# Row weights moved from the experts' probabilities to their outputs, and two transfers moved to GpSimd's DMA queue

## The chip, the core and the metric

The kernel runs on one core of one Trainium2 chip. A core has engines that run in parallel, each taking its own instructions in order: TensorE (PE, matrix products into the accumulator memory PSUM), VectorE (DVE), ScalarE (ACT), GpSimd (POOL) and SyncE (SP). They wait for one another by semaphores. A DMA is issued by an instruction of some engine; while that engine waits for something, the DMAs behind the wait are not issued. The metric is device time in microseconds (us), lower is better. Time before: 808.7 us, median of 3 runs (806.05 to 811.82).

## What is computed

For each of 4 batches (768 tokens, model width 384 = 8 heads of 48) three layers run in a row.

1. A linear attention with a complex decay per token and channel: `S = a*S + k v^T`, `y = q S`, where `a` is scaled to a magnitude of at most 0.999. It is done in 6 chunks of 128 tokens.
2. A gated MLP: `h = relu(x w_in)`, `h * sigmoid(conv3(h))`, times `w_out`.
3. Four attention experts, causal, head width 64, with gates: the two largest of 4 logits per token are kept and normalised.

```
logits = x @ w_gate ; w = softmax over the 2 largest
for e in 0..3:
    a  = exp(scale * q_e k_e^T - rowmax) ; a /= a.sum(-1) + 1e-9
    out += w_e[token] * (a @ v_e) @ wo_e
```

The weight `w_e / rowsum` belongs to a token (a row of `a`), so it may stand at the probabilities or at the product `a @ v_e`.

## The kernel before

Work is written out by hand: each engine has one list of calls, and `main(b)` of each holds one batch. Work of the next batches is spliced in as fill. A batch has these stages, named as in the rest of the text (b counts from 0):

- **Scan**: 6 chunks c. PE does `scores`, `transpose_k`, `rotate`, `outputs`, `gain`; DVE masks the scores and keeps the state (`state_step` reads the decays `gcol`); ACT copies `k` (`copy_k`) and the result (`copy_x`). The q and k of a chunk come by `load_heads(b, c)` into one of three slots, so chunk 3 takes the slot of chunk 0.
- **MLP**, then **projections** of q, k, v for the experts, both on PE.
- **Expert loop**: 12 slots t = three pairs of query tiles times four experts; in a slot one long and one short query tile ("sides" 0 and 1) are worked on. PE `expert_scores(t+2)`, DVE `row_max`, ACT `probs` (exponential, with the row sum into `zsum`), DVE `row_sums` and `scale_probs` (every probability times 1/sum times gate), PE `transpose_probs`, ACT `copy_probs`, PE `expert_out`; after each pair ACT `copy_o`, PE `final` (times `wo`), ACT `copy_out`, and a store to HBM.
- **Boundary**: what is left of the last pair beside the first chunk of the next batch's scan.

Preparation of the next batches has three units u of two chunks each. ACT and DVE make the gates of batch b+2 (`squares`, `gate_sumsq`, `magnitude`, then `ln`, `guess`, `norm`, `write_w`; the square root and the logarithm need different ACT tables, and each change is a table load, `exp_tables` being one) and DVE makes q and k of batch b+1 (`inverse`, `scale_qk`, `qk_product`), which `store_unit` writes to HBM and `load_heads` fetches back. `decay` writes `gp`, and `move_decay` takes it to HBM and back into `gcol`, in two steps with a wait between.

All DMAs are on SP's queue, in this order around the end of a batch: `load_heads(b+1, 2)`, `load_a(b+2, 1)`, `store_out(b, 0)`, `store_out(b, 1)`, `move_decay(b+1)`, `store_unit(b+1, 2)`, `load_a(b+2, 2)`, `store_out(b, 2)`, a wait until all outputs of the batch have landed (line 516) and an increment that frees the output buffer (line 517), and then `load_heads(b+1, 3)`. In ACT's list, unit 2 of batch b+2 is prepared inside the scan of batch b+1 (for b+1 = 1 and 2): `squares` after chunk 1, `magnitude`, `exp_tables`, `ln`, `guess` after chunk 2, ahead of `copy_k` of chunk 4. `copy_out` of pair 1 waits until pair 0 has been stored.

Of the kernel before, what the change touches and what calls it, by code (L numbers as in the profile page):

```python
# [36 lines left out]
ALU = mybir.AluOpType  # L37
# [3 lines left out]
P = 128  # L41
# [45 lines left out]
def program(nc, a_in, qk_in, v_in, w_in, conv_w, w_out, w_q, w_k, w_vg, w_o, consts, out, g_dram, qk_dram):  # L87
    with ExitStack() as ctx:
# [49 lines left out]
        zsum = sb("zsum", [P, SLOTS, 2])  # L138
# [31 lines left out]
        mask_parts = attn[:, attn.shape[1] - 4 * P:]  # L170
        xT = heads[:, 0:KT * S].rearrange("p (k s) -> p k s", k=KT)
# [20 lines left out]

        def query_tile(t, side):

            pair = t // E
            return pair if side else NC - 1 - pair

        def expert(t, side):

            return (t % E) ^ side

# [75 lines left out]
        s_zz = sem("row_sum_steps")  # L279
        s_ps = sem("probs_scaled")  # L280
# [7 lines left out]
        s_ff = sem("out_buffers_free")  # L288
# [109 lines left out]
        def _(sp):  # L398
# [18 lines left out]
            def move_decay(b, u, c0, c1):  # L417

                n = decays(b, u)
                sp.wait_ge(s_gd, n)  # L420
                sp.dma_start(g_dram[:, c0:c1, :].rearrange("(i p) c r -> p i (c r)", p=P),
                             gp[:, :, c0:c1, :].rearrange("p i c r -> p i (c r)")).then_inc(s_gs, 16)
                sp.wait_ge(s_gs, 16 * n)
                for part in range(2):
                    sp.dma_start(gcol[part * D:(part + 1) * D, :, 2 * c0:2 * c1],
                                 g_dram[:, c0:c1, :].rearrange("(h d) c r -> d h (c r)", d=D)).then_inc(s_gl, 16)

# [20 lines left out]
            def store_out(b, pair):  # L448
                for side in range(2):
                    sp.wait_ge(s_fe[side], PAIRS * b + pair + 2)  # L450
                for side in (1, 0):
                    i = query_tile(pair * E, side)
                    sp.dma_start(out[bass.ds(b, 1), i * P:(i + 1) * P, :].rearrange("b p n -> (b p) n"),
                                 fin[:, side, :]).then_inc(s_out[side], 16)

            sp.sem_inc(s_ff, 1)
# [19 lines left out]
            move_decay(0, 0, 0, 1)  # L476
# [3 lines left out]
            move_decay(0, 1, 1, 3)  # L480

            def main(b):
                more = b + 1 < B
                load_heads(b, 3)
                if b == 0:
                    load_a(1, 1)
                    move_decay(0, 2, 3, 5)
                    store_unit(0, 2)
                    load_a(1, 2)
# [27 lines left out]
                sp.sem_inc(s_ff, 1)  # L517

            for b in range(B):
                main(b)  # L520


        @block.scalar
        def _(act):
# [57 lines left out]
            def relu(b, mt):  # L582
                if mt == 1:
                    act.wait_ge(s_ff, b + 1)
# [41 lines left out]
            def probs(b, t, side):  # L626
                if side == 0:
                    act.wait_ge(s_nm, 2 * SLOTS * b + 2 * t + 2)
                if t >= 2:
# [5 lines left out]
                                     accum_out=zsum[:, t, side:side + 1]).then_inc(s_e, 1)  # L635
# [7 lines left out]

            def copy_o(b, pair, side):

                act.wait_ge(s_o[side], SLOTS // 2 * b + 2 * pair + 2)
# [11 lines left out]
            def main(b):  # L658
                more = b + 1 < B
                for c in range(NC):  # L660
                    if c + 1 < GAINS:
                        copy_k(b, c + 1)
                    if b and more and c < UNITS - 1:
# [59 lines left out]
                gates(b)  # L723
# [11 lines left out]
                for t in range(SLOTS):  # L735
                    copy_probs(b, t)
                    for side in range(2):
                        if t + 2 < SLOTS:
                            probs(b, t + 2, side)
                    if t >= E and t % E < 2:  # L740
# [52 lines left out]
        def _(dve):  # L793
# [259 lines left out]
            def row_sums(b, t):  # L1053

                z = zsum[:, t, :]
                dve.wait_ge(s_e, 2 * SLOTS * b + 2 * t + 2)
                dve.tensor_scalar(z, z, 1e-9, None, ALU.add).then_inc(s_zz, 1)
                dve.wait_ge(s_zz, 2 * (SLOTS * b + t) + 1)
                dve.reciprocal(z, z).then_inc(s_zz, 1)

            def scale_probs(b, t, side):
                i, e = query_tile(t, side), expert(t, side)
                dve.wait_ge(s_zz, 2 * (SLOTS * b + t) + 2)
                row = prob[side][:, t % 2, 0:keys(t, side)]
                dve.tensor_scalar(row, row, zsum[:, t, side:side + 1], gate[:, i, e:e + 1],
                                  ALU.mult, ALU.mult).then_inc(s_ps, 1)

            def main(b):
# [6 lines left out]
                for c in range(0 if b else 2, NC):  # L1075
# [7 lines left out]
                    if b and more and c == 2:  # L1083
                        gate_sumsq(b + 1, UNITS - 1)
# [37 lines left out]
                expert_gates(b)  # L1122
                if more:
                    inverse(b + 1, 0)
                expert_gates2(b)
                if more:
                    w_sumsq(b + 1, 2)
                    scale_qk(b + 1, 0)
                for side in range(2):
                    row_max(b, 0, side)  # L1130
                if more:
# [483 lines left out]
```

## Time and profile before

| | |
|---|---|
| median of 3 runs | 808.7 us |
| profiled execution, first to last instruction | 808.9 us |
| busy: PE, DVE, ACT, POOL | 688.4 (85%), 613.9 (76%), 396.5 (49%), 0.2 us |
| DMA packets' time, share of 16 engines' span, SP's queue | 30.0% |
| the chain that ended last: PE, DVE, DMA, ACT | 46%, 33%, 10%, 5% |

The profile gives no other time for the profiled execution than its span. Busy time is the time in which an engine had an instruction running. The granted clock is TensorE's: 1.00 is 2.4 GHz, and a value below it means that a part of the stretch ran at 1.2 GHz. The share of busy time is a mean over stages with different limits, so the rows below are read by stage.

### The profile page before, as it was taken

Reading aid. Unit: us, or ns where it says so; the run is one execution under the profiler, and the core shown is the slowest. Engines: PE = TensorE matmul, PEld = TensorE weight load, DVE = VectorE, ACT = ScalarE, POOL = GpSimd, SP = SyncE. Lnnn points to the kernel's source line nnn. Section 1 sums busy time; section 2 is a strip of 40 time slices with the busy share of each in tenths; the row PEclk is TensorE's granted clock in tenths of the full one; section 3 lists DMA queues with packets and bytes.
Section 4 is the critical chain, followed back from the end, with each engine's and each line's share of the span. In section 5 each row is a group of like instructions: output and inputs, shape, how many; then the busy total and the mean of one; then the engine's idle time right before and its main releaser. Section 6 shows DMA issues by size and latency. Waiting matters only on the chain.

```text
span 808.9 us, 13053 instructions
## 1 busy us (share of the span) xinstructions
PE 688.4 (85%) x5160; PEld 515.6 (64%) x5160; DVE 613.9 (76%) x1234; ACT 396.5 (49%) x723; POOL 0.2 (0%) x4
## 2 busy tenths in 40 slices
PE   0025737999999988999999898999999999999998
PEld 0024636876656676876656677876657788776575
DVE  4999996899888756799988766799888765541463
ACT  6503055533757644533757653533766424333465
POOL 0000000000000000000000000000000000000000
PEclk9999577999999987999999998999999999999999
DMA  8384452410028461410018561410026540000001
GB/s 326 163 233 118 119 143 55 156 40 0 1 72 226 135 177 41 156 40 1 0 59 228 150 173 41 158 39 1 0 79 184 152 112 10 0 1 1 0 22 40
DMA packets 95837, 73.84 MB, mean 91 GB/s; under 512 B 10912, under 2 KB 87968, under 8 KB 95136
## 3 DMA queue, kind: packets, MB, share of 16 engines
q1 hardware_dynamic: 95776, 73.01, 30.0%
q8 instruction: 41, 0.67, 0.4%
q14 instruction: 20, 0.16, 0.1%
HBM read 49.34 MB, written 23.65 MB: 90 GB/s over the span
## 4 chain that ended last, share of the span: by engine, by line
PE 46%; DVE 33%; DMA 10%; ACT 5%; issue 3%; SPq 3%; DVEq 0%; ACTq 0%
PE wide L1371 6%; DVE cv L1010 5%; PE wide L1342 5%; PE wide L1390 4%; PE wide L1267 4%; PE wide L1332 4%; DVE m L839 3%; DMA out_dram<-h 3%; PE wide L1425 3%; PE wide L1366 3%; DMA heads_dram<-araw 3%; PE bank L1441 2%; PE wide L1279 2%; DMA heads<-heads_dram 2%; DVE heads L1014 2%
## 5 line engine op out<-in xcount | busy, mean ns | idle before, releaser
L1332 PE MATMUL wide<-x_hi_lo,win_hi 128*128 128x384 f32 x384 | 109.0, 353 | 1.5 <-DVE x_hi_lo L972 1.5
L1342 PE MATMUL wide<-heads,wout 128*128 128x384 f32 x256 | 89.6, 493 | 5.8 <-DVE heads L1014 5.8
L1267 PE MATMUL wide<-heads 96*128 96x128 f32 x384 | 58.9, 317 | 26.0 <-DMA heads<-heads_dram 26.0
L1010 DVE SCALAR_TENSOR_TENSOR cv<-h,wconv,cv 128x768 f32<-128x768 f32 x64 | 64.8, 1013 | 12.9 <-ACT cv L595 11.1
L1267 PEld LDWEIGHTS wide<-heads 96*128 96x128 f32 x384 | 54.7, 226 | 31.0 <-DMA heads<-heads_dram 27.5
L1050 DVE TENSOR_REDUCE nmax<-wide 128x1 f32<-128x768 f32 (+2 forms) x96 | 55.2, 616 | 24.7 <-PE wide L1399 24.6
L1332 PEld LDWEIGHTS wide<-x_hi_lo,win_hi 128*128 128x128 f32 x384 | 69.9, 188 | 6.1 <-issue 3.4
L1342 PEld LDWEIGHTS wide<-heads,wout 128*128 128x128 f32 x256 | 46.9, 189 | 37.7 <-DVE heads L1014 11.7
L1254 PE MATMUL wide<-ident,heads 96*128 96x96 f32 x160 | 20.6, 284 | 55.9 <-DMA heads<-heads_dram 55.9
L1390 PE MATMUL wide<-attn 64*128 64x512 f32 (+3 forms) x256 | 65.0, 482 | 2.3 <-ACT attn L618 2.3
L590 ACT ACTIVATE h<-wide 128x384 f32<-128x384 f32 x64 | 29.8, 491 | 71.4 <-DVE heads L1014 40.2
L1332 PE MATMUL wide<-x_hi_lo,win_lo 128*128 128x384 f32 x192 | 64.6, 336 | 0.0
L642 ACT ACTIVATE xs<-wide 128x896 f32<-128x896 f32 x48 | 44.0, 917 | 41.8 <-PE wide L1425 41.8
L963 DVE TENSOR_TENSOR attn<-wide,cmask 128x512 f32<-128x512 f32 x48 | 32.4, 688 | 29.7 <-PE wide L1267 25.3
L1254 PEld LDWEIGHTS wide<-ident,heads 96*128 96x128 f32 x160 | 18.5, 167 | 56.4 <-issue 56.4
L600 ACT ACTIVATE cv<-cv 128x768 f32<-128x768 f32 x32 | 27.0, 843 | 49.9 <-DVE cv L1010 49.7
L1014 DVE TENSOR_TENSOR heads<-h,cv 128x768 f32<-128x768 f32 x32 | 30.5, 954 | 26.2 <-ACT cv L600 26.2
L1279 PE MATMUL wide<-v,cv 128*96 128x48 f32 x320 | 37.2, 278 | 14.7 <-ACT cv L572 14.7
L1441 PE MATMUL bank<-xs,attn 128*64 128x128 f32 x672 | 46.4, 279 | 2.5 <-ACT h L656 2.3
L1279 PEld LDWEIGHTS wide<-v,cv 128*96 128x96 f32 x320 | 34.7, 193 | 19.0 <-issue 19.0
L1342 PE MATMUL bank<-heads,wout 128*128 128x384 f32 x128 | 46.5, 486 | 0.0
L1441 PEld LDWEIGHTS bank<-xs,attn 128*64 128x64 f32 x672 | 35.8, 136 | 15.9 <-ACT xs L642 8.1
(138 smaller groups left out, 1389.4 us busy)
## 6 DMA issues: line engine op xcount, KB each, us to landing
heads<-heads_dram SPq DMA_DIRECT2D x96, 192.0 KB, 3.6
araw<-a_in SPq DMA_DIRECT2D x12, 768.0 KB, 6.6
araw<-qk_in SPq DMA_DIRECT2D x12, 768.0 KB, 6.7
heads_dram<-m SPq DMA_DIRECT2D x24, 384.0 KB, 2.8
heads_dram<-araw SPq DMA_DIRECT2D x24, 384.0 KB, 3.2
v<-v_in SPq DMA_DIRECT2D x4, 1536.0 KB, 6.8
out_dram<-h SPq DMA_DIRECT2D x24, 192.0 KB, 4.2
wout<-w_out_t SPq DMA_DIRECT2D x1, 1536.0 KB, 12.0
```

The source lines that it names most:

```text
L642: nc.scalar.activation(probT[:, t % PROBT, :], wide[2][:, 0:KEYS], ACT.Copy).then_inc(s_pc, 1)
L1010: STT(cb, hb[:, tap:tap + S], wconv[:, mt, tap:tap + 1], cb, ALU.mult, ALU.add).then_inc(s_c, 1)
L1014: TT(hgate(mt), h[:, mt % 2, 1:S + 1], cv[:, mt % 2, :], ALU.mult).then_inc(s_hg, 1)
L1050: dve.tensor_reduce(nmax[:, t, side:side + 1], slot_scores(t, side), AXX, ALU.max, negate=True).then_inc(s_nm, 1)
L1254: last = nc.tensor.transpose(low[part][:, hh * 2 * D:(hh + 1) * 2 * D], k_of(c, 4 * part + hh), ident[0:2 * D, 0:2 * D])
L1267: last = MM(low[2 + quad][:, hh * P:(hh + 1) * P], k_of(c, hd), q_of(c, hd), start=True, stop=True)
L1279: last = MM(b5[0:2 * D, hd * D:(hd + 1) * D], ktok[:, c % 2, hd * 2 * D:(hd + 1) * 2 * D], values(v[:, c], hd), start=True, stop=True)
L1332: last = MM(low[u % 2][:, 0:NT], w[:, k, mt * P:(mt + 1) * P], xs[:, k, n * NT:(n + 1) * NT], start=(k == 0 and part == 0), stop=(k == KT ...
L1342: last = MM(mlp_bank[u][:, 0:NT], wout[:, mt, k * P:(k + 1) * P], hgate(mt)[:, n * NT:(n + 1) * NT], start=(mt == 0), stop=(mt == MT - 1))
L1371: last = MM(bank_u[:, 0:NT], w[:, k, i * P:(i + 1) * P], xT[:, k, n * NT:(n + 1) * NT], start=(k == 0), stop=(k == KT - 1))
L1390: MM(slot_scores(t, side)[:, lo:hi], qT[rows, e // 2, i * P:(i + 1) * P], kT[rows, e // 2, lo:hi], start=True, stop=hi != keys(t, side))
L1441: last = MM(out_bank[side][rows, o:o + P], vx[:, j, e * HD:(e + 1) * HD], probT[:, (t + r) % PROBT, span(t, side)][:, j * P:(j + 1) * P], ...
```

## The change

Four things, in one diff.

1. `row_sums` and `scale_probs` go. The probabilities stay unscaled. After a pair's four slots DVE makes `(1/(sum+1e-9)) * gate` for the 2 x 4 columns (`row_weights`); ACT repeats each column 64 times into a 128 x 512 tile (`repeat_weights`); PE turns it round by two 128 x 128 transposes a side into the unused half of the output bank (`spread`); `copy_o` waits for that, and DVE multiplies the copied output by it (`weigh_out`) before `final`.
2. `move_decay` and `store_out` go from SP's list to a new list of GpSimd; the wait for the landed outputs goes from SP to ACT's `relu(b, 1)`, and to the end of GpSimd's list.
3. DVE's work for batch b+1 is regrouped (`prepare`): all products of unit 2 and `decay` are made in slots 4 to 8, and no longer after the loop; `expert_gates` and `gates` come after the first `row_max`.
4. Unit 2 of batch b+2: `squares`, `gate_sumsq` and `magnitude` go to the end of the expert stage; in the scan only `ln` and `guess` are left, after the table load of chunk 0.

```diff
@@ SP
-                store_out(b, 0)
-                store_out(b, 1)
                 if more:
-                    move_decay(b + 1, UNITS - 1, 0, NC - 1)
                     store_unit(b + 1, UNITS - 1)
                 if b + 2 < B:
                     load_a(b + 2, UNITS - 1)
-                store_out(b, 2)
-                for r in range(2):
-                    sp.wait_ge(s_out[r], 16 * NC // 2 * (b + 1))
-                sp.sem_inc(s_ff, 1)
+        @block.gpsimd
...
+            for u, c0, c1 in ((0, 0, 1), (1, 1, 3), (2, 3, 5)):
+                move_decay(0, u, c0, c1)
+            for b in range(B):
+                store_out(b, 0)
+                store_out(b, 1)
+                if b + 1 < B:
+                    move_decay(b + 1, UNITS - 1, 0, NC - 1)
+                store_out(b, 2)
+            for side in range(2):
+                pool.wait_ge(s_out[side], 16 * PAIRS * B)
@@ ACT
+            def repeat_weights(b, pair):
+                n = PAIRS * b + pair
+                act.wait_ge(s_zz, 4 * n + 4)
+                if n:
+                    for side in range(2):
+                        act.wait_ge(s_sp[side], n)
+                nc.scalar.activation(wide_weights.rearrange("p (e d) -> p e d", d=HD),
+                                     zsum[:, pair].rearrange("p s e -> p (s e)").unsqueeze(2)
+                                     .broadcast_to([P, 2 * E, HD]), ACT.Copy).then_inc(s_zr, 1)
             def copy_o(b, pair, side):
-                act.wait_ge(s_o[side], SLOTS // 2 * b + 2 * pair + 2)
+                act.wait_ge(s_sp[side], PAIRS * b + pair + 1)
...
-                    if b and more and c < UNITS - 1:
+                    if b and more and c < UNITS:
...
-                    if b and more and c == 1:
-                        squares(b + 1, UNITS - 1)
-                    if b and more and c == 2:
-                        magnitude(b + 1, UNITS - 1)
-                        exp_tables()
-                        ln(b + 1, UNITS - 1)
-                        guess(b + 1, UNITS - 1)
...
                 for side in range(2):
                     copy_o(b, PAIRS - 1, side)
+                if b + 2 < B:
+                    squares(b + 2, UNITS - 1)
                 for side in range(2):
                     copy_out(b, PAIRS - 1, side)
+                if b + 2 < B:
+                    magnitude(b + 2, UNITS - 1)
@@ DVE
+            def row_weights(b, pair):
+                z, n = zsum[:, pair], 4 * (PAIRS * b + pair)
...
+                    TT(z[:, side], z[:, side], gate[:, i], ALU.mult).then_inc(s_zz, 1)
+            def weigh_out(b, pair, side):
+                n = PAIRS * b + pair + 1
+                dve.wait_ge(s_oe[side], n)
+                TT(oT[:, side, :], oT[:, side, :], spread_weights(side), ALU.mult).then_inc(s_os[side], 1)
...
                 for t in range(SLOTS):
                     for side in range(2):
                         if t + 2 < SLOTS:
                             row_max(b, t + 2, side)
-                    if t + 1 < SLOTS:
-                        row_sums(b, t + 1)
-                        for side in range(2):
-                            scale_probs(b, t + 1, side)
+                    if t == 1:
+                        expert_gates2(b)
+                    if t % E == E - 1:
+                        row_weights(b, t // E)
+                    if t > E and t % E in (1, 2):
+                        weigh_out(b, t // E - 1, t % E - 1)
                     if more:
+                        prepare(b + 1, t)
+                    if b + 2 < B and t in (9, 10):
+                        gate_sumsq(b + 2, t - 9)
+                for side in range(2):
+                    weigh_out(b, PAIRS - 1, side)
                 if b + 2 < B:
+                    gate_sumsq(b + 2, UNITS - 1)
@@ PE
+            def spread(b, pair, side):
+                pe.wait_ge(s_zr, PAIRS * b + pair + 1)
+                for r in range(E // 2):
+                    last = MM(spread_weights(side)[:, r * P:(r + 1) * P],
+                              wide_weights[:, (2 * side + r) * P:(2 * side + r + 1) * P],
+                              ident[:], start=True, stop=True, is_transpose=True)
+                last.then_inc(s_sp[side], 1)
             def final(b, pair, side):
-                pe.wait_ge(s_oe[side], PAIRS * b + pair + 1)
+                pe.wait_ge(s_os[side], PAIRS * b + pair + 1)
```

## Rows read from the trace of the kernel before

**Rows 1.** Windows: length, busy PE, PEld, DVE, ACT, POOL, clock, DMA share, GB/s.
```profile
234.38:274.27 39.89, 37.39 (x324) 26.38 (x323) 36.98 (x92) 28.79 (x62) 0.00 (x0) 1.00 0.62 173
...
282.62:328.69 46.07, 38.47 (x539) 32.46 (x537) 30.13 (x57) 19.41 (x30) 0.00 (x0) 0.85 0.37 100
...
417.35:457.86 40.51, 37.40 (x325) 26.38 (x323) 37.60 (x93) 28.79 (x62) 0.00 (x0) 1.00 0.61 171
...
466.20:509.31 43.11, 37.55 (x539) 31.33 (x537) 30.25 (x57) 19.42 (x30) 0.00 (x0) 0.88 0.35 92
...
598.01:635.93 37.92, 37.24 (x324) 26.34 (x322) 34.67 (x89) 26.14 (x60) 0.00 (x0) 1.00 0.51 146
...
644.28:677.59 33.31, 32.73 (x540) 27.60 (x538) 21.16 (x39) 8.30 (x19) 0.00 (x0) 1.00 0.30 85
...
763.56:801.09 37.53, 37.31 (x324) 26.33 (x322) 24.49 (x64) 26.03 (x60) 0.00 (x0) 1.00 0.06 22
801.09:808.90 7.81, 4.53 (x36) 2.95 (x36) 0.00 (x0) 1.75 (x4) 0.00 (x0) 1.00 0.15 54
```

**Rows 2.** PE's timeline, scan of batch 1: start, us, work, [idle before <- releaser].
```profile
287.65 0.86 PE L1318 MATMUL wide<-attn,v 128*32 128x128 f32 x24
...
299.08 3.79 PE L1267 MATMUL wide<-heads 96*128 96x128 f32 x16 [3.76 <-DMA heads<-heads_dram]
...
308.70 2.05 PE L1267 MATMUL wide<-heads 96*128 96x128 f32 x16
...
315.89 2.77 PE L1279 MATMUL wide<-v,cv 128*96 128x48 f32 x16 [3.26 <-ACT cv L572]
...
321.31 2.37 PE L1267 MATMUL wide<-heads 96*128 96x128 f32 x16
```

**Rows 3.** PE's timeline, the same work in the scan of batch 3.
```profile
656.91 2.05 PE L1267 MATMUL wide<-heads 96*128 96x128 f32 x16
...
663.72 2.05 PE L1267 MATMUL wide<-heads 96*128 96x128 f32 x16
```

**Rows 4.** PE's timeline, the scan of batch 2.
```profile
480.62 2.15 PE L1267 MATMUL wide<-heads 96*128 96x128 f32 x16 [1.72 <-DMA heads<-heads_dram]
```

**Rows 5.** SP's issue timeline, end of batch 0: start, us, line, transfer, count.
```profile
262.54 11.22 SPq L453 DMA_DIRECT2D out_dram<-h  x4
...
292.71 18.01 SPq L445 DMA_DIRECT2D heads<-heads_dram  x12
```

**Rows 6.** What SP's queue waited for, whole run: us in total, times, longest.
```profile
SPq L517 <- DMA out_dram<-h: 12.9, 4, 4.9
```

**Rows 7.** ACT's timeline: end of batch 0, then the scan of batch 1.
```profile
269.83 0.49 ACT L656 ACTIVATE h<-bank 128x384 f32<-128x384 f32 x1 [1.83 <-DMA out_dram<-h]
...
309.73 1.28 ACT L533 ACT_TABLE_LOAD   x1
```

**Rows 8.** Groups by line and shape: busy us, mean ns of one, idle before.
```profile
L1065 DVE TENSOR_SCALAR cv<-cv,zsum,gate 128x768 f32<-128x768 f32 x16 | 10.9, 679 | 0.6
...
L633 ACT ACTIVATE cv<-wide,nmax 128x512 f32<-128x512 f32 x16 | 10.9, 681 | 0.0
...
L981 DVE TENSOR_TENSOR attn<-wide,st 96x384 f32<-96x384 f32 x16 | 8.9, 554 | 19.4 <-PE wide L1279 19.3
```

**Rows 9.** PE's timeline in the expert loop of batch 3.
```profile
763.56 0.87 PE L1425 MATMUL wide<-ident,cv 128*128 128x128 f32 x6
```

**Rows 10.** DVE's timeline in the same loop.
```profile
782.54 1.16 DVE L1050 TENSOR_REDUCE nmax<-wide 128x1 f32<-128x512 f32 x2 [1.35 <-PE wide L1399]
```

**Rows 11.** DMA issues: engine, count, KB each, median us to landing.
```profile
heads<-heads_dram SPq DMA_DIRECT2D x96, 192.0 KB, 3.6
...
gcol<-decay_dram SPq DMA_DIRECT2D x6, 15.0 KB, 2.0
...
decay_dram<-gp SPq DMA_DIRECT2D x3, 15.0 KB, 3.0
```

**Rows 12.** DVE's timeline: first use of `gcol` in the scan of batch 1.
```profile
285.21 0.55 DVE L998 TENSOR_TENSOR attn<-attn,gcol 96x384 f32<-96x384 f32 x1
```

More of the change, by code:

```diff
@@ L191, in program, with spread_weights @@
         out_bank = [b6, b7]
+        def spread_weights(side):
+            return out_bank[side][:, 2 * P:4 * P]
         def query_tile(t, side):
@@ L202, in expert, with row_sum @@
             return (t % E) ^ side
+        def row_sum(t, side):
+            e = expert(t, side)
+            return zsum[:, t // E, side, e:e + 1]
         def keys(t, side):
@@ L415, in load_v @@
                              v_in[bass.ds(b, 1)].rearrange("b p n -> (b p) n")).then_inc(s_v, 16)
[L417 to L426, printed above, removed]
             def store_unit(b, u):
@@ L513, in main, with _, move_decay, store_out @@
                     load_a(b + 2, UNITS - 1)
-                store_out(b, 2)
-                for r in range(2):
-                    sp.wait_ge(s_out[r], 16 * NC // 2 * (b + 1))
-                sp.sem_inc(s_ff, 1)
             for b in range(B):
                 main(b)
+        @block.gpsimd
+        def _(pool):
+            def move_decay(b, u, c0, c1):
+                n = decays(b, u)
+                pool.wait_ge(s_gd, n)
+                pool.dma_start(g_dram[:, c0:c1, :].rearrange("(i p) c r -> p i (c r)", p=P),
+                             gp[:, :, c0:c1, :].rearrange("p i c r -> p i (c r)")).then_inc(s_gs, 16)
+                pool.wait_ge(s_gs, 16 * n)
+                for part in range(2):
+                    pool.dma_start(gcol[part * D:(part + 1) * D, :, 2 * c0:2 * c1],
+                                 g_dram[:, c0:c1, :].rearrange("(h d) c r -> d h (c r)", d=D)).then_inc(s_gl, 16)
+            def store_out(b, pair):
+                for side in range(2):
+                    pool.wait_ge(s_fe[side], PAIRS * b + pair + 2)
+                for side in (1, 0):
+                    i = query_tile(pair * E, side)
+                    pool.dma_start(out[bass.ds(b, 1), i * P:(i + 1) * P, :].rearrange("b p n -> (b p) n"),
+                                 fin[:, side, :]).then_inc(s_out[side], 16)
+            for u, c0, c1 in ((0, 0, 1), (1, 1, 3), (2, 3, 5)):
[8 more added lines that the diff above has]
+                pool.wait_ge(s_out[side], 16 * PAIRS * B)
         @block.scalar
@@ L582, in relu @@
             def relu(b, mt):
-                if mt == 1:
-                    act.wait_ge(s_ff, b + 1)
+                if mt == 1 and b:
+                    for side in range(2):
+                        act.wait_ge(s_out[side], 16 * PAIRS * b)
                 if mt >= 2:
@@ L1130, in main @@
                     row_max(b, 0, side)
+                expert_gates(b)
                 if more:
                     inverse(b + 1, 1)
-                row_sums(b, 0)
-                for side in range(2):
-                    scale_probs(b, 0, side)
-                if more:
-                    qk_products(b + 1, 0, 1)
+                    qk_product(b + 1, 0, 1, 1)
                 for side in range(2):
                     row_max(b, 1, side)
+                if more:
+                    qk_product(b + 1, 0, 1, 0)
                 for t in range(SLOTS):
@@ L1163, in main @@
[L1163 to L1171 removed]
+                    if t == 1:
+                        expert_gates2(b)
+                    if t % E == E - 1:
+                        row_weights(b, t // E)
@@ new lines, in main, with prepare @@
+                    if t > E and t % E in (1, 2):
+                        weigh_out(b, t // E - 1, t % E - 1)
+                    if more:
+                        prepare(b + 1, t)
+                    if b + 2 < B and t in (9, 10):
+                        gate_sumsq(b + 2, t - 9)
+                for side in range(2):
+                    weigh_out(b, PAIRS - 1, side)
+                if b + 2 < B:
+                    gate_sumsq(b + 2, UNITS - 1)
+            def prepare(b, t):
+                if t == 0:
+                    qk_products(b, 0, 0)
+                elif t == 1:
+                    scale_qk(b, 1)
+                elif t == 2:
+                    qk_products(b, 1, 1)
+                elif t == 3:
+                    qk_products(b, 1, 0)
+                elif t == 4:
+                    inverse(b, 2)
+                elif t == 5:
+                    scale_qk(b, 2)
+                elif t == 6:
+                    qk_products(b, 2, 1)
+                elif t == 7:
+                    qk_products(b, 2, 0)
+                elif t == 8:
+                    decay(b, UNITS - 1, 0, NC - 1)
@@ L1500, in main @@
                     expert_out(b, SLOTS // 2 - 1, side)
+                    spread(b, PAIRS - 1, side)
                 if more:
```

78 lines of the change are left out of this document (22 added, 56 removed).

## The prediction, made before the changed kernel was run

> **What bounds the kernel now.** I read the windows by stage first, because the page's 85% for PE is a mean. In the expert loops PE is busy 37.39, 37.40, 37.24 and 37.31 us, nearly the whole of 39.89, 40.51, 37.92 and 37.53 us [rows 1]. Batch 3 has no preparation for a later batch on DVE (24.49 us busy against 36.98 in batch 0) and its loop is hardly shorter than that of batch 2. So the loop is PE's, and all idle time that a lighter DVE could give back there is 2.5 + 3.1 + 0.7 + 0.2 = 6.5 us in the four batches.
>
> The scans show the opposite. PE has the same work in each (540 matrix instructions, give or take a record), but the scan takes 46.07 us in batch 1, 43.11 in batch 2 and 33.31 in batch 3, with a granted clock of 0.85, 0.88 and 1.00 [rows 1]. PE's timeline says where the 12.8 and 9.8 us go. In batch 1 it stands still for 3.76 us until chunk 3's q and k have come, and for 3.26 us until ACT has copied k [rows 2]. After each, the same 16 products take 3.79 or 2.37 us, against 2.05 in batch 3 [rows 2, 3]: after the idle time part of the work runs at the lower of the clock's two levels, 1.2 GHz. From where PE fell idle (299.08 - 3.76 = 295.32) to the scores of chunk 4 it is 13.38 us, against 6.81 in batch 3, so the first stall costs 6.6 us with its slow time; the next chunk takes 12.61 us (308.70 to 321.31), so the second costs 5.8 [rows 2, 3]. Batch 2 waits 1.72 us at the first place [rows 4]; taking 5.8 for the second and 0.6 left over, its first stall costs 3.4.
>
> **Why PE waits there.** SP issues in order. Its four stores of pairs 0 and 1 occupy it from 262.54 to 273.76 us, and the load of chunk 3 goes out at 292.71 [rows 5], though chunk 0's outputs, which free its slot, were done at 288.51 [rows 2]. Just ahead of it stands the wait for landed outputs: 12.9 us in all, 4.9 at the longest [rows 6]. The second stall is ACT's own order: at 309.73 a table load begins [rows 7], the square root, a second load, the logarithm and the exponential follow, and the k copy of chunk 4 stands behind them. A third wait lies at the loop's end: `copy_out` of pair 1 starts at 269.83 after waiting 1.83 us for pair 0's store [rows 7], which SP had issued late; PE's idle 2.5 and 3.1 us in the loops of batches 0 and 1, against 0.2 to 0.7 in the others, are mostly this.
>
> **Part by part.** The profile has one time for its execution, the span of 808.9 us; it is 0.2 above the median of 808.7, so the sum is made against 808.9.
>
> *Scan of batches 1 and 2: -20.6 us.* With stores and decays on another queue, SP stands waiting for chunk 0's outputs when they come. Four issues and 3.6 us to landing [rows 11] give about 5.5 us, inside the 6.8 us of a chunk; batch 3's loads, without other traffic, came in time, its row having no idle bracket [rows 3]. On ACT the `squares`, `magnitude` and both table loads leave the scan. I take batch 3's 33.3 us and add 1.0, because in batches 1 and 2 DVE also has `norm` and `write_w` (its busy time there is 30 us against 21, [rows 1]). PE needs a mask only a chunk later, so this mostly hides; if it does not, the next wait is PE for DVE's state. 46.1 - 34.3 = 11.8 and 43.1 - 34.3 = 8.8. Bounds: 22.6 if the fill costs nothing, 10.8 if only ACT's stall goes (5.8 and 5.8, less a little under 1).
>
> The Trainium skill, "DMA: Bandwidth & Descriptors", section "Issuing engines are not separate DMA queues", speaks against this: all queues end on the same 16 engines, and issuing from several "will only save the time on the sequencer". By that rule SP's share of the gain would be small, and the sum would be the second rival's below. I go by the rows, since what they show is not bandwidth (DMA share 0.37 in that scan, [rows 1]) but instructions standing behind a wait in order.
>
> What moves is 24 stores, 6 decay stores and 12 decay loads, 42 issues, off SP and onto GpSimd, whose list holds nothing else. The wait for landed outputs goes to ACT ahead of `relu(b, 1)` of the next batch, with ACT's MLP work behind it; a whole scan lies between it and the last store, so I cost it at zero.
>
> *Expert loops: +3.0 us.* Floor 37.3 us of PE. Added inside the loop are 8 transposes a batch (pairs 0 and 1); six like them take 0.87 us [rows 9], so 0.145 each with the end counted whole, 1.2 in all. `final` now waits for copy, then DVE's product. DVE has two maxima first (1.16, [rows 10]) and the product of 128 x 256: the nearest row, one operand in PSUM, has 384 columns in 0.554 us [rows 8], so between two thirds of that and all of it; I take 0.45, nearer to the former. PE meanwhile has seven transposes, 1.0 us, so the second `final` of pair 0 waits about 0.6. In batches 0 to 2 DVE's fuller slots (two maxima, two products, weights) make it late by an estimated 0.8 once more; nothing, if it keeps up. 37.3 + 1.2 + 0.6 = 39.1 for batch 3, 39.9 for the others: 0.0, -0.6, +2.0, +1.6. The removed scalings (at most 0.68 us each, 24 a batch, [rows 8]) are therefore worth little: DVE's time was not the bound. The third wait above is in these numbers. ACT gains 12 copies of 512 columns at about 0.68 [rows 8], one in four slots, and is busy 26 to 29 of 38 to 40 us [rows 1]; they are covered by PE, except for pair 2, whose copy comes while PE runs the first long product. The regrouped DVE work ends earlier; without PE's cover it would cost itself.
>
> *Boundaries: +1.8 us.* Four transposes each, 3 x 0.6. The mask of the next chunk 0 now stands behind two `weigh_out` and a `gate_sumsq` that waits for ACT's `squares`. I make it end as PE's last `final` ends, so I cost it at zero; bounds 0 and +1.5 each.
>
> *End of the kernel: +1.0 us.* Two transposes, a product and a semaphore more before the last `final`, some 0.5 beside the 7.81 us now [rows 1], and 0.5 for a store from GpSimd's queue. No row shows a DMA of that queue. From below it could be as fast as SP's (0); from above, I allow one more landing of the small decay transfer (2.0 us, [rows 11]).
>
> *Everything before batch 0's MLP: 0.* The decays leave SP's queue there too, but the loads behind them wait for DVE's products. Bounds -1 and +1.
>
> Sum: -20.6 + 3.0 + 1.8 + 1.0 = -14.8, so 794.1 us.
>
> **Rivals.**
> *1. GpSimd's queue is late (slower).* `move_decay` now follows two pairs of stores in GpSimd's list and has two dependent steps, 3.0 and 2.0 us to landing on SP [rows 11], about 6.5 with the issues. The pair-1 stores of batch 0 ended on SP at 273.76 [rows 5] and DVE used `gcol` at 285.21 [rows 12]: 11.5 us, so there are 5 to spare. If each of five issues (two stores, one store and two loads of decays) takes 3 us more on GpSimd, `gcol` is 10 us late at three boundaries, and DVE, with masks and state behind that wait, stands as long, PE with it: 794 + 30 = 824 us before any slow clock. It decides from 1 us more an issue on; from 2.5 us (7.6 late, three times) the kernel is over 1% slower. For it: the trace has no DMA of GpSimd. Against: the transfers are few and small.
> The Trainium skill, "SBUF — State Buffer", section "SBUF: two separate sides", has a mechanism for it: descriptors of a GpSimd DMA cannot be written while DVE runs an instruction in a two-port mode, and it gives 620 ns grown to 3100. No run here shows that yet.
>
> *2. The queue was not the cause (no change).* Chunk 3's load would be late anyway, by the store of q and k or by traffic, and pair 1's stall stays. Then 6.6 + 3.4 and twice 2.4 come back: 794.1 + 14.8 = 808.9. Against it: the load went out 4.2 us after its slot was free.
>
> *3. The new chain bounds the loop.* Copy, product, `final` wait at every pair and side, not at one or two: six waits of about 0.6 to 1 us, some 3 more in each batch, 12 in all: 806. For it: PE has no slack. Against: the calls are spaced by a slot.
>
> **Chances.** Forecast 0.70; rival 1 0.13; rival 2 0.09; rival 3 0.08. The forecast's own range is 786 (scan gain at its bound, no new waits, no loss at the end) to 802 (boundary waits of 1.5 and 2 us a batch more in the loops). The stated range, 784 to 806, adds the rivals' near side. A measurement of this kernel tells about 1% from no change. Faster by over 1% (under 800.6): nearly all of the forecast, 0.69; within 1%: rivals 2, 3 and the forecast's edge, 0.17; slower: rival 1, with a little for what I do not see, 0.14.
>
> **What would show it.** Right: scans of 34 to 35 us in batches 1 and 2 at a clock near 1.00, no idle bracket at chunk 3's scores or behind the k copy of chunk 4; loops of 39 to 40 us; the load of chunk 3 issued within half a microsecond of the release of its slot. Wrong: DVE's `state_step` of chunk 0 waiting for `gcol`; `copy_out` waiting for stores; PE's `final` idle before most pairs; or scans still above 38 us.

## The result and the profile after

The changed kernel took 802.6 us (median of 12 runs, 801.3 to 807.9) against 809.7 us (12 runs, 804.8 to 814.1) for the kernel before: ratio 0.992, 95% interval 0.9895 to 0.9944. It is faster by 7.1 us, inside the range, but by a little less than half of the 14.8 us forecast. The profiled spans are 802.5 and 808.9 us. Slower executions of a kernel (more than 1.5% above its fastest) are left out of the ratios here, and the profiles of e9 and e10 below are of such executions, so their scans are not read.

Windows by stage of the changed kernel, columns as in [rows 1]: for batches 0 to 2 the expert loop, the boundary and the next scan, and last the loop of batch 3 together with the end.

```profile
235.68:275.55 39.87, 39.21 (x332) 27.30 (x331) 30.48 (x71) 29.96 (x65) 2.38 (x5) 1.00 0.76 212
275.55:284.61 9.06, 9.06 (x82) 7.37 (x81) 2.82 (x5) 6.92 (x11) 1.87 (x3) 1.00 0.39 123
284.61:319.62 35.01, 33.12 (x540) 27.81 (x538) 29.95 (x59) 15.35 (x27) 1.13 (x2) 0.99 0.29 81
408.82:448.69 39.87, 39.21 (x332) 27.31 (x331) 30.47 (x71) 29.96 (x65) 2.32 (x5) 1.00 0.77 219
...
457.75:492.36 34.61, 32.73 (x539) 27.59 (x537) 29.52 (x58) 15.35 (x27) 1.13 (x2) 1.00 0.30 82
581.02:620.89 39.87, 39.21 (x332) 27.31 (x331) 28.64 (x69) 27.43 (x63) 2.66 (x5) 1.00 0.61 174
...
749.23:802.48 53.25, 44.52 (x372) 30.62 (x370) 16.16 (x43) 29.60 (x68) 3.22 (x6) 0.98 0.07 23
```

Against [rows 1]: the scans of batches 1 and 2 fell from 46.07 and 43.11 to 35.01 and 34.61 us, at a clock of 0.99 and 1.00 in place of 0.85 and 0.88. PE now fills 39.21 of 39.87 us of the loops of batches 0 to 2; batch 2's loop grew from 37.92. The boundary was 8.35 us and is 9.06. What had been 37.53 + 7.81 us behind batch 3's projections is 53.25.

Three timelines of the changed kernel: SP's issue of chunk 3's load in the scan of batch 1, PE at the end of chunk 0's outputs and at the one bracket (idle time ahead of an instruction, with its releaser) left in that scan, and the end of the kernel.

```profile
290.61 15.46 SPq L444 DMA_DIRECT2D heads<-heads_dram  x12
```
```profile
289.64 0.86 PE L1350 MATMUL wide<-attn,v 128*32 128x128 f32 x24
...
317.33 0.43 PE L1350 MATMUL bank<-attn,v 128*32 128x128 f32 x8 [1.89 <-DVE x_hi_lo L997]
```
```profile
794.65 0.49 ACT L681 ACTIVATE h<-bank 128x384 f32<-128x384 f32 x1 [0.80 <-PE bank L1491]
795.70 1.07 POOL L521 DMA_DIRECT2D out_dram<-h  x2 [7.11 <-ACT h L681]
```

The last output copy of the kernel before, whose program ended at 808.90:

```profile
805.65 0.49 ACT L656 ACTIVATE h<-bank 128x384 f32<-128x384 f32 x1 [0.80 <-PE bank L1449]
```

Chunk 0's outputs end at 290.50 and SP issues at 290.61; before, 4.2 us lay between. The brackets at chunk 3's scores and behind the k copy of chunk 4 [rows 2] are gone. At the end, the last copy is done at 795.14, both stores are issued by 796.77, and the program ends at 802.48: 7.3 us behind the copy. Before, it ended 2.8 us behind the copy.

What issuing costs on GpSimd, by groups of transfers (busy us, mean ns of one | idle before):

```profile
L521 POOL DMA_DIRECT2D out_dram<-h x24 | 13.1, 551 | 656.0 <-ACT h L681 656.0
L513 POOL DMA_DIRECT2D gcol<-decay_dram x12 | 7.7, 649 | 17.7 <-DMA decay_dram<-gp 17.7
L509 POOL DMA_DIRECT2D decay_dram<-gp x6 | 4.7, 775 | 97.2 <-DVEq L934 97.2
```

### The profile page after: what moved, and what is told of

It reads as the page before. It is cut to its first block, busy times and chain, and to the rows that moved or that the text cites. A ratio compares the mean times of both kernels' runs of the same rounds, so it can differ in the third digit from the quotient of the medians.

```text
span 802.5 us, 13041 instructions
## 1 busy us (share of the span) xinstructions
PE 688.6 (86%) x5208; PEld 513.3 (64%) x5208; DVE 571.1 (71%) x1114; ACT 397.4 (50%) x731; POOL 25.7 (3%) x46
## 4 chain that ended last, share of the span: by engine, by line
PE 61%; DVE 30%; DMA 3%; issue 3%; ACT 2%; SPq 0%; POOL 0%; DVEq 0%; POOLq 0%; ACTq 0%
PE wide L1422 7%; PE wide L1403 6%; PE bank L1473 5%; DVE cv L1035 5%; PE wide L1457 5%; PE wide L1299 5%; PE wide L1374 5%; PE wide L1364 4%; PE bank L1491 4%; DVE m L864 3%; PE wide L1311 3%; PE wide L1398 3%; DVE m L863 2%; DVE heads L1039 2%; PE bank L1374 2%
## 5 line engine op out<-in xcount | busy, mean ns | idle before, releaser
L1374 PE MATMUL wide<-heads,wout 128*128 128x384 f32 x256 | 89.6, 493 | 5.8 <-DVE heads L1039 5.8
L1299 PE MATMUL wide<-heads 96*128 96x128 f32 x384 | 55.5, 305 | 20.2 <-DMA heads<-heads_dram 20.2
L1299 PEld LDWEIGHTS wide<-heads 96*128 96x128 f32 x384 | 51.5, 215 | 24.5 <-DMA heads<-heads_dram 20.9
L604 ACT ACTIVATE h<-wide 128x384 f32<-128x384 f32 x64 | 29.9, 491 | 72.6 <-DVE heads L1039 40.2
L614 ACT ACTIVATE cv<-cv 128x768 f32<-128x768 f32 x32 | 27.0, 844 | 49.9 <-DVE cv L1035 49.6
L1422 PEld LDWEIGHTS wide<-attn 64*128 64x128 f32 x256 | 25.5, 184 | 26.4 <-issue 12.0
L1311 PE MATMUL wide<-v,cv 128*96 128x48 f32 x320 | 34.6, 266 | 9.0 <-ACT cv L585 9.0
```

The costliest lines, as they stand in the source:

```text
L1299: last = MM(low[2 + quad][:, hh * P:(hh + 1) * P], k_of(c, hd), q_of(c, hd), start=True, stop=True)
L1311: last = MM(b5[0:2 * D, hd * D:(hd + 1) * D], ktok[:, c % 2, hd * 2 * D:(hd + 1) * 2 * D], values(v[:, c], hd), start=True, stop=True)
L1374: last = MM(mlp_bank[u][:, 0:NT], wout[:, mt, k * P:(k + 1) * P], hgate(mt)[:, n * NT:(n + 1) * NT], start=(mt == 0), stop=(mt == MT - 1))
L1422: MM(slot_scores(t, side)[:, lo:hi], qT[rows, e // 2, i * P:(i + 1) * P], kT[rows, e // 2, lo:hi], start=True, stop=hi != keys(t, side))
```

## The experiments

One table for all kernels, in us, from PE's timeline of each profile. "From MLP 0" is the time from batch 0's MLP to the end. What lies ahead of it is left out: it took 142.5 to 148.6 us, and both ends of that come from kernels whose opening is the same code (e4 and e1), so no difference of a few us there is put down to an edit. Each row is one execution. "Weights" stands for parts 1 and 3 of the change together: every kernel with row weights also has VectorE's regrouped work, and no run separates the two.

| kernel | from MLP 0 | loops 0, 1, 2 | boundaries 0, 1 | scans 1, 2 | last loop and end |
|---|---|---|---|---|---|
| before | 664.1 | 39.9, 40.5, 37.9 | 8.4, 8.3 | 46.1, 43.1 | 45.4 |
| changed | 656.9 | 39.9, 39.9, 39.9 | 9.1, 9.1 | 35.0, 34.6 | 53.3 |
| e1 last store on SP | 651.2 | 39.9, 39.9, 39.9 | 9.1, 9.1 | 34.6, 34.6 | 48.8 |
| e14 SP awaits last store | 655.7 | 39.9, 39.9, 39.9 | 9.1, 9.1 | 35.8, 35.1 | 51.3 |
| e3 queue alone | 652.7 | 38.1, 37.9, 37.9 | 8.4, 8.3 | 38.2, 39.3 | 49.9 |
| e13 weights alone | 663.5 | 39.9, 39.9, 39.9 | 9.1, 9.1 | 41.3, 40.2 | 48.8 |
| e4 queue and weights | 664.8 | 39.9, 39.9, 39.9 | 9.1, 9.1 | 39.2, 39.3 | 53.3 |
| e2 weights and moved gate work | 674.8 | 39.9, 39.9, 39.9 | 16.7, 17.9 | 38.3, 38.3 | 48.8 |
| e5 as e2, decays on GpSimd | 676.3 | 39.9, 39.9, 39.9 | 13.2, 14.7 | 37.8, 47.1 | 48.8 |
| e9 queue and moved gate work, e1's end | 672.4 | 38.4, 38.0, 37.9 | 15.7, 16.8 | 47.1, 38.4 | 45.5 |
| e10 as e9, norm moved | 670.1 | 38.4, 39.5, 37.9 | 16.0, 16.0 | 44.6, 35.9 | 45.5 |
| e8 changed, e1's end, norm moved | 650.3 | 39.9, 39.9, 39.9 | 9.1, 9.1 | 33.3, 33.3 | 48.8 |
| e11 queue, e1's end, gate work split | 642.0 | 38.6, 38.6, 37.9 | 8.3, 8.4 | 35.1, 35.0 | 45.5 |
| e12 as e11, norm moved | 641.8 | 38.7, 39.6, 37.9 | 8.4, 8.4 | 33.5, 33.5 | 45.5 |

"Moved gate work" (part 4) is unit 2's squares, magnitude and sums at the end of the expert loop, its logarithm and first guess at chunk 2 behind the table load of chunk 0. "Norm moved" is unit 1's normalisation, from chunk 3 of the scan to behind its last chunk.

**The end of the kernel.** First, the last two stores on SP, with semaphores of their own:

```
-                store_out(b, 2)                    # GpSimd
+                if b + 1 < B:
+                    store_out(b, 2)
+            ...                                    # SP, behind main(B - 1)
+                sp.dma_start(out[...], fin[:, side, :]).then_inc(s_last[side], 16)
```

> The changed kernel with one difference: the last two output stores (batch 3, pair 2) are issued and awaited by SP, all other stores and the decays stay on GpSimd's queue. Theory A, a store on GpSimd's queue as the last thing costs the end: from the end of the last output copy to the end of the span 7.35 us fall to about 2.8 us, as before the change, and the span from 802.5 to about 798. Rival B, any use of GpSimd's queue in the kernel costs at its end, whenever it was: the 7 us stay, span about 802. All stages ahead of the end as in the changed kernel, within 0.5 us each.

799.5 us, ratio 0.9914 (0.9878 to 0.9949); the last stage fell from 53.25 to 48.83 us, everything else stayed. The same two rows in its trace, and the end at 799.81:

```profile
796.40 0.49 ACT L691 ACTIVATE h<-bank 128x384 f32<-128x384 f32 x1 [0.80 <-PE bank L1501]
796.98 0.84 SPq L506 DMA_DIRECT2D out_dram<-h  x2
```

SP issues 0.09 us behind the copy, GpSimd 0.56; the end comes 2.9 us behind the copy, not 7.3. GpSimd's queue was used all through this kernel too, so theory A holds: it is the store at the end that costs, 4.4 us of it. To see which part of it, only the wait for landing was moved from GpSimd to SP:

> The changed kernel with the last wait moved: GpSimd still issues the last two stores, SP waits for their landing, and GpSimd has nothing left to do behind its issue. Theory, what costs the end is that GpSimd's queue still had a store under way when the program closes: the last stage stays at 53.2 us (7.35 us behind the last output copy). Rival, GpSimd is slow to see its own store landed: the last stage falls by some 4 us to about 49.3 us.

Neither: 51.33 us, 1.9 less (one run, 805.3 us, not enough to time it). GpSimd's last issue ends at 799.39, the end is at 803.19:

```profile
798.32 1.07 POOL L523 DMA_DIRECT2D out_dram<-h  x2 [7.11 <-ACT h L681]
```

So 3.8 us pass behind the last thing that GpSimd did, whoever awaits the data. In the changed kernel, where its last act is to wait for a landing (2.3 us from the issue in the median), some 4 us pass behind that. Both fit a closing of GpSimd's own of about 4 us that starts when it is done, and which e1 hides beside PE's last work; what it consists of is not shown.

**The queue alone.** The kernel before with GpSimd's list of the changed kernel, SP's stores, decays and landing wait removed, ACT waiting for the landed outputs itself:

```
-                    act.wait_ge(s_ff, b + 1)
+                    act.wait_ge(s_out[side], 16 * PAIRS * b)    # b > 0, both sides
```

> The kernel before with the queue's part alone: outputs and decays on GpSimd's queue, ScalarE waiting for the landed outputs itself; scaled probabilities and the order of all other work as before. Theory: the idle time for heads at chunk 3's scores goes (scans of batches 1 and 2 shorter by about 6.6 and 3.4 us), the one for the copy of k at chunk 4, behind unit 2's gate work, stays in part; the end is longer by 4.6 us, chunk 2's heads later by 1.3 us; span 808.9 - 10 + 5.9 = about 805. Rival, the gain of the scans comes with the moved gate work: scans as before, span about 815.

802.2 us, ratio 0.9941 (0.9905 to 0.9978). The scans gave 7.8 and 3.8 us, the loops of batches 0 and 1 another 1.8 and 2.6 (pair 0's late store), the end took 4.5. The heads' bracket is gone and the one behind ACT is left, 3.27 us against 3.26 in [rows 2]:

```profile
306.27 1.53 PE L1282 MATMUL wide<-v,cv 128*96 128x48 f32 x16 [3.27 <-ACT cv L574]
```

From MLP 0 on, this part alone gave 11.5 us in its profile, more than the whole change in its own (7.2). The timed runs do not confirm that order: their ratios stand the other way, 0.9941 and 0.9920, with overlapping intervals, and the profiled execution of e3 was the fastest of its ten (798.5 us), that of the changed kernel 2.1 us above its median.

What held the load of chunk 3 in the kernel before can be read one step further. In batch 2:

```profile
469.73 1.02 SPq L453 DMA_DIRECT2D out_dram<-h  x2
475.73 15.33 SPq L445 DMA_DIRECT2D heads<-heads_dram  x12
```
```profile
471.23 0.86 PE L1318 MATMUL wide<-attn,v 128*32 128x128 f32 x24
```

Pair 2's stores had been issued by 470.75, before chunk 0's outputs freed the slot at 472.09; in batch 1 these times are 287.63 (rows under e13) and 288.51. So the stores' places in the list were no longer what the load waited for, but the wait for their landing, 4.8 and 4.9 us. e3 moves that wait from SP to ACT together with the 42 transfers. No run leaves the transfers on SP and moves the wait alone, so how much of the scans' 11.6 us needs GpSimd's queue is not shown; such a kernel would also keep SP's store at the end.

**The row weights**, with VectorE's regrouped work but without the queue and the moved gate work:

> The changed kernel with the queue's part undone and unit 2's gate work back in the scan: the row weights alone. Theory, they add TensorE work to loops that it bounds: loop of batch 2 39.87 us against 37.92 before, boundaries 9.06, last stage 48.8 against 45.4 us; scans of batches 1 and 2 with the heads' wait back, 43 to 46 us; span 808.9 + 1.9 + 2.1 + 3.4 = about 816, loops of batches 0 and 1 unchanged at 39.9 to 40.5 us, since SP's late stores cost there what the new work would. Rival, the freed VectorE gives back in the loops and scans what TensorE pays: span 809 or less.

808.5 us of span (one run): the expected price and the rival's result. Loop 2 is 1.96 us longer, three boundaries 0.7 each, the end 3.4; but the scans came out at 41.3 and 40.2, not 43 to 46. Its brackets in the scan of batch 1, SP's issues ahead of it, and SP's issues in the kernel before:

```profile
297.74 2.05 PE L1297 MATMUL wide<-heads 96*128 96x128 f32 x16 [1.47 <-DMA heads<-heads_dram]
...
311.74 2.58 PE L1309 MATMUL wide<-v,cv 128*96 128x48 f32 x16 [3.27 <-ACT cv L580]
```
```profile
273.63 0.45 SPq L431 DMA_DIRECT2D decay_dram<-gp  x1
275.93 0.84 SPq L435 DMA_DIRECT2D gcol<-decay_dram  x2
...
284.33 0.84 SPq L463 DMA_DIRECT2D out_dram<-h  x2
```
```profile
273.80 2.43 SPq L421 DMA_DIRECT2D decay_dram<-gp  x1
278.82 0.84 SPq L425 DMA_DIRECT2D gcol<-decay_dram  x2
...
286.61 1.02 SPq L453 DMA_DIRECT2D out_dram<-h  x2
```

The wait for heads is 1.47 us, not 3.76: pair 2's stores leave 0.07 us behind their copies (these end at 284.26), where they had left 3.3 us behind (283.31). Ahead of them stands the decay's way through memory, 5.0 us from the first issue to the second against 2.3 here; 2.0 us of the difference is the first issue itself, 2.43 us against 0.45. Why is not shown, and such an issue occurs in this kernel too (2.34 us, at 630.16). So in this one execution the scans give back what TensorE pays, but how much of that belongs to the weights is not shown.

**Queue and weights, unit 2's gate work back in the scan:**

```
+                    if b and more and c == 2:          # ACT, behind copy_x(b, 2)
+                        magnitude(b + 1, UNITS - 1)
+                        exp_tables()
+                        ln(b + 1, UNITS - 1)
+                        guess(b + 1, UNITS - 1)
```

> The changed kernel with unit 2's squares, magnitude, table loads and sums of the next batch put back in the scan, as in the kernel before; queues and row weights as in the changed kernel. Theory, this work stood ahead of ScalarE's copies of k and x: the scans of batches 1 and 2 are longer by 3 to 5.8 us each, the expert loops 0 to 1.5 us shorter; span 806 to 813. Rival, it hid beside late heads and costs nothing once they come in time: scans 35 us, span about 802.

812.1 us, ratio 1.0058 (1.002 to 1.0097), the scans longer by 4.2 and 4.7 us with the 3.27 us bracket back, the loops unchanged: PE covers the moved work there. In the same comparison the queue alone took 802.2: with the queue in place, weights cost 10 us by the timed runs. The moved gate work returns 7.9 by the profiles (e4 to the changed kernel).

**The moved gate work without the queue**, and then with only the decays on GpSimd:

> The changed kernel with outputs and decays back on SP, its waits for landed outputs included; row weights and the place of unit 2's gate work as in the changed kernel. Theory, SP's in-order waits made the heads of chunk 3 late: the idle time for the heads at chunk 3's scores is back in the scans of batches 1 and 2 (about 3.8 and 1.7 us, 6.6 and 3.4 us of scan with what follows), and the end gives back 4.6 us; span about 807 to 809. Rival, the heads were late for another reason that the rest of the change cured: scans stay at 35.0 and 34.6 us, span about 798.

825.1 us, ratio 1.0224 (1.0144 to 1.0304): worse than either forecast. The place was wrong too: its scans are longer by 3.3 and 3.7 us without a bracket for heads, at a clock of 0.90, and the idle time lies ahead of them, in boundaries of 16.7 and 17.9 us. Its SP, ACT and PE there:

```profile
284.62 0.55 SPq L414 DMA_DIRECT2D araw<-a_in  x1
...
291.57 0.84 SPq L463 DMA_DIRECT2D out_dram<-h  x2
```
```profile
289.25 1.48 ACT L536 ACTIVATE m<-araw 128x1536 f32<-128x1536 f32 x1 [7.77 <-DMA araw<-a_in]
290.64 0.85 ACT L676 ACTIVATE h<-bank 128x384 f32<-128x384 f32 x2
```
```profile
292.48 3.75 PE L1294 MATMUL wide<-heads 96*128 96x128 f32 x16 [7.44 <-DVE attn L983]
```

The moved `squares` needs the gates' input of two batches ahead. SP's load of it stands behind stores, decay and unit 2's q and k; with ACT's order, the last output copy stands behind `squares`, and DVE and PE behind that. In the changed kernel the same load goes out at 273.37, 11 us earlier.

> The changed kernel with the output stores back on SP, its waits for the copies and for the landed outputs included; the decays stay on GpSimd's queue. Theory, the stores' waits held what stands behind them on SP: the boundaries behind batches 0 and 1 are longer than the changed kernel's 9.06 us by some 4 us (the run with both back on SP had 16.7 and 17.9 us, of which the decay's two transfers are some 3.5 us), and the scans stay at about 38.3 us. Rival, the decays' round trip through memory was what held SP: boundaries about 9 us, scans about 35 us. The end, with GpSimd's queue idle for the last 170 us, gives back 4.4 us in either case.

824.5 us (one run). The boundaries are 13.2 and 14.7 us: of the excess over 9.06 us in e2 (7.6 and 8.8) the stores carry 4.1 and 5.6, the decays 3.5 and 3.2, as the theory had it. Its scan of batch 2 ran at a clock of 0.72 and is not read.

**The moved gate work without the weights**, with the queue and SP's last store:

> The kernel before with the queue's part, unit 2's gate work moved from the scan to the end of the expert loop and the last two stores on SP; probabilities scaled as before, no row weights. Theory, the row weights cost TensorE time in loops that it bounds already and give nothing back: loops 37.9 us, boundaries 8.4 to 9 us, scans of batches 1 and 2 35 us, last stage 45.5 us, span about 784 (start 144 us). Rival, the row weights made the room on VectorE and ScalarE that the moved gate work needs: loops or boundaries of batches 0 and 1 longer by 2 to 4 us each than that, span 790 to 793.

813.5 us, ratio 1.0051 (1.0013 to 1.0088): the theory fell. The boundaries are longer, as the rival has it, but by over 7 us each where it named 2 to 4. ACT, PE, SP and DVE at the first boundary:

```profile
288.92 1.48 ACT L540 ACTIVATE m<-araw 128x1536 f32<-128x1536 f32 x1 [7.50 <-DMA araw<-a_in]
```
```profile
292.14 3.76 PE L1277 MATMUL wide<-heads 96*128 96x128 f32 x16 [7.18 <-DVE attn L973]
```
```profile
284.32 0.55 SPq L404 DMA_DIRECT2D araw<-a_in  x1
```
```profile
278.48 1.82 DVE L960 TENSOR_TENSOR araw<-araw,W 128x768 f32<-128x768 f32 x2
```

The load went out at 284.32 though SP's queue was free of stores: it needs the buffer of unit 2's q and k, whose last product DVE ends at 280.3, and whose store has to land. In this kernel DVE makes these products behind the loop, as before the change, with all the scalings ahead of them; in the changed kernel they are done by 264.6. So the move needs the queue for SP and the early products for VectorE. Whether the regrouping alone would bring them early enough beside the scalings, without row weights, no run shows. With unit 1's normalisation also moved behind the scan:

> The same as the run without row weights, and unit 1's normalisation behind the scan. Theory: scans of batches 1 and 2 33.3 us, span 1.3 us less for each, about 781. Rival: what the scans give is taken back in the MLP stages, span about 784.

814.5 us, ratio 1.0029 (0.9986 to 1.0071), the boundaries at 16 us. Nothing follows for the normalisation.

**Two ways on.** With the weights: the normalisation out of chunk 3, and e1's end.

```
-                    if b and more and 1 <= c < NC - 1:
+                    if b and more and 1 <= c < 3:
...
-                if more and b == 0:
-                    norm(1, 1)
+                if more:
+                    norm(b + 1, 1)
...
```

> The changed kernel with two differences: the last two output stores on SP, and in batches 1 and 2 the normalisation of unit 1 of the next batch moved from chunk 3 of the scan behind its last chunk, its planes written in the first MLP block, as batch 0 has it. Theory, the normalisation held the low parts of x that chunk 5's outputs wait for: the 1.89 us of idle TensorE go, scans of batches 1 and 2 fall from 34.6 us to 33.3 us, as batch 3's; MLP stages as before within 0.5 us; the end 48.8 us; span about 795 with a start of 146 us. Rival, VectorE is short of time in the first MLP blocks: MLP stages of batches 1 and 2 longer by 1 to 3 us, no gain.

796.5 us, ratio 0.9858 (0.9811 to 0.9905). The scans are 33.3 us, the 1.89 us bracket is 0.58, and the MLP stages take 60.26 us against 59.3 to 59.9 in kernels without this move: 0.4 to 0.9 us each of the 1.3 given back. Without the weights, the queue alone with e1's end and unit 2's gate work split over chunks 2 and 3:

```
                         magnitude(b + 1, UNITS - 1)
+                    if b and more and c == 3:
                         exp_tables()
                         ln(b + 1, UNITS - 1)
                         guess(b + 1, UNITS - 1)
```

> The kernel before with the queue's part, the last two stores on SP, and unit 2's gate work left in the scan but split: its magnitude behind chunk 2's copy of x as before, its table load, logarithm and first guess behind chunk 3's. No row weights. Theory, only the length of the work ahead of chunk 4's copy of k counts (the queue alone left 3.27 us of idle TensorE there, and the part moved is 1.28 + 0.94 + 0.84 = 3.06 us): idle time there under 0.5 us, scans of batches 1 and 2 about 35 us, loops 37.9, boundaries 8.35, last stage 45.5 us; span about 786 with a start of 144 us. Rival, the moved part holds chunk 3's or 4's copies of x in its turn: scans 37 us or more, span 790.

790.7 us, ratio 0.9834 (0.9775 to 0.9894). As expected the scans are 35.0 us and the bracket at the k copy of chunk 4 is gone (one of 2.14 us for the low part of x is left); the loops of batches 0 and 1 are 0.7 us longer than expected.

> The same, and unit 1's normalisation moved from chunk 3 behind the scan. Theory: the last idle time in the scan (0.58 us for the low part of x, with what it trails) goes too, scans 33.3 to 34 us, MLP stages up by 0.9 us as in the other kernel with this move (60.26 against 59.37 us): no gain beyond 1 us, span 785 to 787. Rival: VectorE, which also scales probabilities here, is late in the MLP: span 790.

789.2 us, ratio 0.9822 (0.977 to 0.9874), no different from e11 from MLP 0 on: what the scans give (1.55 us each) the MLP stages (0.9 each) and the loop of batch 1 (1.0) take back all but 0.2. Both intervals lie below that of the changed kernel (0.9895 to 0.9944), that of e11 just so. Window rows of the first stages of e12:

```profile
233.82:272.52 38.70, 37.31 (x324) 26.34 (x323) 35.83 (x90) 28.78 (x62) 1.96 (x4) 1.00 0.59 174
272.52:280.87 8.35, 8.35 (x79) 7.00 (x78) 5.34 (x8) 4.99 (x9) 2.28 (x4) 1.00 0.92 241
280.87:314.36 33.49, 32.77 (x539) 27.60 (x537) 26.16 (x49) 19.31 (x30) 1.13 (x2) 1.00 0.37 108
```

## Why the prediction was half right

*Scan, -20.6 us.* Right: -11.1 and -8.5 are -19.6. Both causes were as named, SP's order (e3: the bracket for heads goes, that for ACT stays) and ACT's (e4: with unit 2 back in the scan, that for ACT alone returns). The 1.0 us added for VectorE's fill was too little: PE waits 1.89 us for the low part of x, behind the normalisation (e8).

The rule weighed there, in the Trainium skill's "DMA: Bandwidth & Descriptors", section "Issuing engines are not separate DMA queues", that issuing from several engines saves only the sequencer's time to issue, does not cover this case: e3 changes only the issuing engine and the place of the waits, and two scans give 11.6 us. What was saved is the time that unrelated transfers stood behind a wait in one list.

*Expert loops, +3.0 us.* The 39.9 us for batches 0 to 2 was met (39.87), but by luck: two errors cancel. PE in the loop of batch 0, then of batch 3:

```profile
257.07 1.56 PE L1491 MATMUL bank<-wo,h 128*128 128x384 f32 x4 [0.66 <-DVE h L1096]
...
265.82 0.44 PE L1483 MATMUL bank<-ident,stage 128*128 128x128 f32 x2
```
```profile
770.62 1.56 PE L1491 MATMUL bank<-wo,h 128*128 128x384 f32 x4 [0.66 <-DVE h L1096]
```

The wait of 0.6 us at the second `final` of pair 0 came as priced. Two transposes took 0.44 us, so the eight cost 1.8 us and not 1.2; the 0.8 us for a late DVE in batches 0 to 2 did not come. In batch 3, where no such 0.8 was priced, the error shows: 40.14 us against 39.1. Measured sum of the four loops +3.9.

*Boundaries, +1.8 us.* +2.1: three times 0.71, nothing else.

*End of the kernel, +1.0 us.* **This step failed.** It measured +5.3 us: 13.13 from the end of batch 3's loop (at 789.37) against 7.81. The added PE work and the longer issue are about 1 us of it. The 0.5 us taken for "a store from GpSimd's queue" was bounded from above by one more landing, 2.0 us; e1 puts it at 4.4. No row of before held a use of that queue, and the bound was taken from a small transfer's landing, which says nothing of what follows it.

*Before batch 0's MLP, 0.* +0.8 to batch 0's MLP and +0.5 from there to its loop, both within what the same code varies by (142.5 to 148.6 us, and 89.6 to 90.1).

*The range.* Its own upper end of 802 us does not come out of the terms given for it: 1.5 us at three boundaries and 2 us in four loops are 12.5 on top of 794.1, so 806.6. The measured 0.8% falls among the outcomes within 1%, which were given 0.17 and put down to rivals 2 and 3 or to that edge; it came from the end instead.

The shortfall of the profiled execution, -6.4 for -14.8, is 8.4 us: 4.3 at the end, 1.3 ahead of batch 0's loop, 1.0 in the scans, 0.9 in the loops, 0.5 in the second MLP, 0.3 at the boundaries, and rounding.

*The rivals.* The first, GpSimd late, did not happen: an issue took 0.55 to 0.78 us, and DVE's state step in the scan of batch 1 found `gcol` there, with no wait (the same at 460.35 and 632.54 in the next two):

```profile
287.20 0.55 DVE L1023 TENSOR_TENSOR attn<-attn,gcol 96x384 f32<-96x384 f32 x1
```

Nor did the growth that the Trainium skill's "SBUF — State Buffer", section "SBUF: two separate sides", describes for a GpSimd DMA under VectorE (620 ns grown to 3100) show in the stores: they landed in 3.3 us in the median, against 4.2 on SP before. The decays' 15 KB stores did land later, in 4.9 us against 3.0 [rows 11]; why is not shown, and `gcol` came in time all the same. The second, that the queue was not the cause, is refuted by e3 as far as the queue goes together with its wait, the third by the loops, which have one wait of 0.66 us each and not six.

*What no step asked.* The sum priced the parts together and never asked what each gives without the others. By the table the row weights, with the regrouped work, cost 12.1 us on top of the queue (e4 less e3): 5.7 in three loops, 2.1 at three boundaries, 3.4 at the end, 0.9 in the scans. The moved gate work, which did not pay without them (e9), returns 7.9. By the profiles that leaves the change 4 us behind the queue alone; by the timed ratios it is 0.2% ahead, which is not clear of noise. What is shown is that parts 1, 3 and 4 together added little to part 2.

## What to carry to other kernels

Read what a wait in an in-order queue holds up, not only who waits on it: taking 24 stores, 18 decay transfers and a wait for landing off SP's list gave 11 us in the profile, and waits like these decided whether the moved gate work paid 8 us (e4 to the changed kernel) or cost 11 (e13 to e2). Price the last transfer of a program by itself, and on the queue on which it was measured. In a loop that TensorE bounds, work taken off another engine is worth only what starts earlier because of it; look for that before adding TensorE work to pay for it.

## What was not expected of the hardware

A store on GpSimd's queue as the program's last act ended it 7.3 us behind the last copy, on SP's 2.8 (before) and 2.9 us (e1); of the difference 1.9 us went when SP awaited the landing (e14). GpSimd took 0.55 us to issue a store, SP 0.42 in e1.
